# Two slices back to back in TensorE's step, scores two tiles ahead, outputs in the keys' bank

**Profile.** How to read it: one execution, slowest core, us unless ns; L and a number is a source line. 1 busy time by engine, 2 the same in 40 slices (tenths; PEclk the granted TensorE clock), 3 DMA queues, 4 the chain that set the end, 5 groups by cost and what they waited for, 6 DMA issues and landing times.

```text
span 1224.7 us, 24996 instructions
## 1 busy us (share of the span) xinstructions
PE 1199.5 (98%) x8335; PEld 1067.0 (87%) x8335; DVE 783.1 (64%) x2340; ACT 551.2 (45%) x1361; POOL 597.3 (49%) x543
## 2 busy tenths in 40 slices
PE   7999999999999999999999999999999999999998
PEld 6788788887887998899899899898898998998997
DVE  7999989989998238867454454454453453453553
ACT  5887777877777354241231332331331322322420
POOL 4777767767767344732623614615515416416310
PEclk9999999999999999999999999999999999999999
DMA  6967463854544632202202202202102101012002
GB/s 171 338 203 297 180 227 111 273 201 154 217 156 199 260 153 70 69 1 69 69 1 69 69 0 69 69 0 69 61 8 69 46 22 69 21 47 69 0 0 77
DMA packets 72943, 130.25 MB, mean 106 GB/s; under 512 B 42016, under 2 KB 42016, under 8 KB 63648
## 3 DMA queue, kind: packets, MB, share of 16 engines
q1 hardware_dynamic: 71648, 128.98, 30.1%
q10 hardware_dynamic: 1216, 0.30, 0.1%
HBM read 110.12 MB, written 19.14 MB: 106 GB/s over the span
## 4 chain that ended last, share of the span: by engine, by line
PE 83%; ACT 5%; DVE 4%; issue 4%; POOL 3%; ACTq 0%; DVEq 0%; POOLq 0%
PE banks L512 24%; PE banks L514 24%; PE banks L513 24%; PE banks L583 3%; PE banks L548 2%; PE banks L669 2%; PE banks L557 2%; POOL g_lo L1393 1%; ACT probs L812 1%; PE banks L574 1%; DVE upper_left L1073 1%; DVE stats L1062 1%; POOL probs L1435 1%; ACT pT L837 1%; PE banks L597 1%
## 5 line engine op out<-in xcount | busy, mean ns | idle before, releaser
L1408 POOL TENSOR_TENSOR w_lo<-wu_raw,w_hi 128x512 fp32r<-128x512 f32 x64 | 82.7, 1304 | 381.1 <-ACT w_hi L915 381.1
L512 PE MATMUL banks<-xo_lo,w_hi 128*128 128x288 f32 x896 | 266.1, 297 | 1.4 <-DVE xo_lo L1163 1.3
L513 PE MATMUL banks<-xo_hi,w_lo 128*128 128x288 f32 x896 | 264.4, 295 | 0.0
L514 PE MATMUL banks<-xo_hi,w_hi 128*128 128x288 f32 x896 | 263.5, 294 | 0.0
L1317 DVE SCALAR_TENSOR_TENSOR x<-banks,plan_e,x 128x512 f32<-128x512 f32 x126 | 94.6, 751 | 239.2 <-PE banks L514 237.9
L512 PE MATMUL banks<-wd_lo,h_hi 128*128 128x512 f32 x576 | 224.9, 390 | 0.0
L514 PE MATMUL banks<-wd_hi,h_hi 128*128 128x512 f32 x576 | 224.5, 390 | 0.0
L513 PE MATMUL banks<-wd_hi,h_lo 128*128 128x512 f32 x576 | 224.4, 390 | 0.0
L1234 DVE TENSOR_TENSOR parts_f<-banks,parts_f 128x288 f32<-128x288 f32 x320 | 145.3, 456 | 73.2 <-PE banks L514 70.6
L987 ACT ACTIVATE h_hi<-parts_f 128x288 fp32r<-128x288 f32 x192 | 84.9, 445 | 236.9 <-DVE parts_f L1234 236.9
L512 PEld LDWEIGHTS banks<-xo_lo,w_hi 128*128 128x128 f32 x896 | 168.0, 187 | 4.3 <-issue 1.7
(11 more groups left out here) (128 smaller groups left out, 2450.6 us busy)
## 6 DMA issues: line engine op xcount, KB each, us to landing
wu_raw<-in_moe_w_dram SPq DMA_DIRECT2D x32, 512.0 KB, 4.0
wd_raw<-in_moe_w_dram SPq DMA_DIRECT2D x32, 512.0 KB, 4.1
wu_hi<-kept_up_hi SPq DMA_DIRECT2D x14, 1024.0 KB, 5.0
wu_lo<-kept_up_lo SPq DMA_DIRECT2D x14, 1024.0 KB, 7.3
wd_hi<-kept_down_hi SPq DMA_DIRECT2D x14, 1024.0 KB, 5.5
wd_lo<-kept_down_lo SPq DMA_DIRECT2D x14, 1024.0 KB, 7.9
q_nat<-in_q_dram SPq DMA_DIRECT2D x60, 72.0 KB, 2.9
wu_raw<-in_moe_w_in_dram SPq DMA_DIRECT2D x8, 512.0 KB, 5.3
```

Source lines behind the costliest of these rows:

```text
L512: pe.matmul(to, a_hi, b_lo, start=first, stop=False, skip_group_check=added)
L513: pe.matmul(to, a_lo, b_hi, start=False, stop=False, skip_group_check=added)
L514: return pe.matmul(to, a_hi, b_hi, start=False, stop=last, skip_group_check=added)
L1408: pool.tensor_tensor(w1_lo[:, i], w1_operand(i), w1_hi[:, i].bitcast(F32), ALU.subtract).then_inc(lo_split["up"], 1)
```

**Starting point.**

- Median of 3 runs: 1226.57 us (1226.24 to 1228.52)
- Profiled execution, its own time: 1226.48 us
- Its span in the profile: 1224.7 us
- PE (matmuls) busy: 1199.5 us, 98%
- PEld (weight loads) busy: 1067.0 us, 87%
- DVE busy: 783.1 us, 64%
- ACT busy: 551.2 us, 45%
- POOL busy: 597.3 us, 49%

**Reference program.**

```python
def _attn_ref(q, k, v):                      # (2, 8, 576, 64)
    scores = scale * np.matmul(q, k.transpose(0, 1, 3, 2))
    kth = np.partition(scores, -32, axis=-1)[..., -32:-31]
    scores = np.where(scores >= kth, scores, -1000000000.0)
    scores = scores - np.max(scores, axis=-1, keepdims=True)
    attn = np.exp(scores)
    attn = attn / (np.sum(attn, axis=-1, keepdims=True) + 1e-09)
    return np.matmul(attn, v)

def _moe_ref(x, w_in, w_out):                # x (1152, 512), d_ff 2048
    h = x @ w_in
    return (h * (1.0 / (1.0 + np.exp(-h)))) @ w_out

def _moe2_ref(x, w_gate, w1, w2):            # 8 experts, all of them on all tokens
    ...                                      # P: softmax of x @ w_gate, 8 rounds of row and column scaling
    for e in range(8):
        out += P[:, e:e + 1] * (np.maximum(x @ w1[e], 0.0) @ w2[e])
```

**Change tried.** TensorE's step becomes: slice, transposes of the next head, slice, values of tile `step - 3`, spread sums, transposes of the probabilities of `step - 2`, scores of `step + 2` (they were those of `step + 1`). The values' product is written to the bank of the transposed keys, in the columns behind them, and no more to the second bank of the transposed probabilities. ScalarE's list is reordered, and VectorE scales a tile's output one step later, at an earlier place of its step.

```diff
@@ transpose_probs, weigh_values, spread_sums (TensorE)
-                need(pe, o_copied, units_by(tile - 1))
...
+                pe.wait_ge(kq_ready, heads_by(tile + 5))
...
-                                last = pe.matmul(ps_t[D * j:D * (j + 1), 1, XO + REST * pp:XO + REST * (pp + 1)],
+                                last = pe.matmul(ps_kq[D * j:D * (j + 1), 0, RO + REST * pp:RO + REST * (pp + 1)],
...
-                            last = pe.matmul(ps_t[D * j:D * (j + 1), 1, XO:XO + P],
+                            last = pe.matmul(ps_kq[D * j:D * (j + 1), 0, RO:RO + P],
...
-                pe.wait_ge(kq_ready, heads_by(tile + 4))
+                pe.wait_ge(kq_ready, heads_by(tile + 5))
@@ TensorE's steps
             transpose_head(1, 0)
+            scores_of(1)
             for step in STEPS:
                 silu_slice(slice_at(step, 0))
+                transpose_head(head_at(step + 2), units_by(step - 4))
+                silu_slice(slice_at(step, 1))
                 if step < NT + FIRST_SLICE:
-                    keep_clock(ps_m[:, 1, 0:P], 4)
-                if step + 1 < ALL:
-                    scores_of(step + 1)
-                if values_last(step):
-                    silu_slice(slice_at(step, 1))
+                    keep_clock(ps_m[:, 1, 0:P], 10)
                 if 0 <= step - 3 < ALL:
                     weigh_values(step - 3)
-                if 0 <= step - 3 < ALL:
                     spread_sums(step - 3)
-                if not values_last(step):
-                    silu_slice(slice_at(step, 1))
-                if step < NT + FIRST_SLICE:
-                    keep_clock(ps_m[:, 1, 0:P], 6)
                 if 0 <= step - 2 < ALL:
                     transpose_probs(step - 2)
-                transpose_head(head_at(step + 2), units_by(step - 3))
+                if step + 2 < ALL:
+                    scores_of(step + 2)
@@ copy_output (ScalarE): reads ps_kq[:, 0, RO:...] in place of ps_t[:, 1, XO:...]
@@ ScalarE's steps
                     copy_pT(step - 3)
-                g_high(slice_at(step - 1, 0))
+                if step + 1 < ALL:
+                    copy_scores(step + 1)
+                if not low_early(step):
+                    g_high(slice_at(step - 1, 0))
+                g_high(slice_at(step - 1, 1))
                 if step % NT == 3 and NT <= step < ALL + NT:
                     split_output(step // NT - 1, 2)
                 take_slice(slice_at(step, 0))
-                if step + 1 < ALL:
-                    copy_scores(step + 1)
+                copy_kq(head_at(step + 2))
                 if 0 <= step - 3 < ALL:
                     widen_inverse(step - 3)
                 if 0 <= step - 2 < ALL:
                     exp_scores(step - 2)
                 if 0 <= step - 1 < ALL:
                     scale_max(step - 1)
-                g_high(slice_at(step - 1, 1))
+                if 0 <= step - 2 < ALL:
+                    guard_sum(step - 2)
+                take_slice(slice_at(step, 1))
+                if step < ALL + 22:
+                    split_pieces(pieces_at(step, 0))
                 if 0 <= step - 3 < ALL:
                     copy_output(step - 3)
-                if 0 <= step - 2 < ALL:
-                    guard_sum(step - 2)
-                if step < ALL + 22:
-                    split_pieces(pieces_at(step, 0))
                 if 0 <= step - 1 < ALL:
                     penalise(step - 1)
+                if low_early(step + 1):
+                    g_high(slice_at(step, 0))
                 if step < ALL + 22:
                     split_pieces(pieces_at(step, 1))
-                take_slice(slice_at(step, 1))
-                copy_kq(head_at(step + 2))
@@ VectorE's steps
                     invert_sum(step - 3)
+                if 0 <= step - 4 < ALL:
+                    scale_output(step - 4)
...
-                if 0 <= step - 3 < ALL:
-                    scale_output(step - 3)
@@ GpSimd's steps
-                if NT <= step < ALL:
-                    sum_pairs(step)
                 if low_early(step):
                     g_low(slice_at(step - 1, 0))
                 if NT <= step < ALL:
+                    sum_pairs(step)
                     take_upper(step)
```

More of the change, by code:

```diff
@@ L145, in split_at @@
     return SPLITS.get(step)
-def values_last(step):
-    return step == ALL + 2
 def taken_early(step):
@@ L327, in build @@
         ps_sums = ps_gate[:, LT:LT + E]
-        XO, RO = P, QT
+        RO = QT
         idented, made = sem("idented"), sem("made")
@@ L848, in copy_output @@
                     act.copy(xt_f32[:, 2 * h:2 * h + 2, 2 * P:QT],
-                             ps_t[:, 1, XO:XO + 2 * REST].rearrange("p (c n) -> p c n", c=2)).then_inc(o_copied, 1)
+                             ps_kq[:, 0, RO:RO + 2 * REST].rearrange("p (c n) -> p c n", c=2)).then_inc(o_copied, 1)
                 else:
                     need(act, xt_lo_done, KD * (tile // NT - 1) + h // 2 + 1)
-                    act.copy(xt_f32[:, h // 2, P * r:P * (r + 1)], ps_t[:, 1, XO:XO + P]).then_inc(o_copied, 1)
+                    act.copy(xt_f32[:, h // 2, P * r:P * (r + 1)], ps_kq[:, 0, RO:RO + P]).then_inc(o_copied, 1)
             def split_output(qr, a):
```

**Predicted.** TensorE and VectorE, both nearly full in the 72 steps with tiles, were taken as the bound. VectorE's 8 us, TensorE following, gave 8 us for 55 steps, about 10 us for all 72: 1216.5 us, range 1206 to 1230 us.

**Effect.** Run time stayed within half a per cent, up by 0.38%.

| | before | after |
|---|---|---|
| Median | 1226.74 us (1226.24 to 1228.52, 6 runs) | 1232.01 us (1231.29 to 1232.91, 6 runs) |
| Ratio after to before | | 1.0038, 95% interval 1.0027 to 1.0049 |
| Profiled execution, its own time | 1226.48 us | 1232.16 us |
| Span | 1224.7 us | 1230.4 us |

The change makes the kernel slower, by 5.3 us. Where the time went is read from the starts of GpSimd's subtraction `probs <- scores, probs`, one per tile, in the two timelines; the last column is worked out from them and the spans.

A forecast was written before the change was run, and what follows sets the result against it.

The forecast's parts named there:

- the prediction had 8: Forecast gain for the 55 steps of the stretch from 80 to 380 us: 8 us.
- TensorE and VectorE are both nearly full, so a gain must take time from both lists.: 72 steps with tiles, about the first 380 us: of 60 us TensorE busy 58.1 to 58.4, VectorE 55.9 to 57.4.
- 8 us of its 18 for certain: VectorE's waits, 80 to 380 us: of about 18 us, the copied scores' 5.2 and copied output's 3.1 should go.
- With both slices together, one change per step goes.: TensorE's changes between kinds of work, where no head lies between slices; with covered waits about 17 of 34 us.
- The scaling comes a step later, so its wait goes.: VectorE's wait for the copied output, 3.1 us from 80 to 380 us, was to vanish.
- The waits of values and scores are covered by the slices.: TensorE's waits for copied probabilities (9.9 us) and queries (2.3 us) were to be covered by the slices ahead.
- the tanh's wait: VectorE's 9.3 us wait for a slice's tanh, 80 to 380 us, was to stay in part, with no clear side.
- The way to the other side: Values wait for key and query copies behind a tanh; new 0.2 us wait in 72 steps, 1241 us; slower by over 0.2%: 0.14.

**Why the prediction was wrong.**

It forecast 1216.5 us, 10 us faster; measured were 1232.0 us, 5.3 us slower.

**The main cause.** The change puts TensorE's values product behind both slices and leaves ScalarE's penalty of the next tile behind the copy of that product. ScalarE works its list in order, so the penalty waits for the values though its own input is there (threshold at 207.20 us, penalty at 209.17 us in the tile looked at). Behind it come GpSimd's subtraction (1.42 us), the copy of the scores for which that frees a slot (0.64 us), then the copies of keys and queries and the exponential, for which TensorE's transposes wait 6.5 us from 80 to 380 us; the transposes delay the next values: a ring over the lists of TensorE, ScalarE and GpSimd. Shown by its removal: with the penalty ahead of the output's copy, and nothing else edited, the kernel took 1226.2 us, and the tiles in the steps with slices took 288.0 us in place of 294.8 (before the change: 291.0). So the penalty's place cost 6.8 us in these steps, and the rest of the new order gains 3.0 us there, where the prediction had 8. With the copy of the scores alone moved behind the first tanh and the copies of keys and queries the changed kernel took 1229.7 us, though TensorE's wait for the exponential did not shrink (6.9 us).

**"TensorE and VectorE are both nearly full, so a gain must take time from both lists."** True of the busy shares, which hardly moved. But full lists on two engines were read as the only bound. The chain through the less full ones, ScalarE and GpSimd (76 to 81% and 67 to 75% busy in the two stretches of 60 us that were read), was put at nothing, and that is what the new order made longer: ScalarE's copy of the output waits 15.9 us for the values where it waited for nothing, and GpSimd's wait for the penalty grew from 70.8 to 91.9 us. This is the step that failed. The term of the sum that it made wrong is VectorE's "8 us of its 18 for certain": its listed waits grew from 19.3 to 21.5 us.

**"With both slices together, one change per step goes."** Wrong. TensorE's idle time without a wait, before the weight loads of slices, values and scores, is 7.4, 7.8 and 8.1 us from 80 to 380 us, and was 7.1, 8.9 and 6.2. The trace shows that it isn't the change between slices and other work that costs: the transposes of the probabilities follow a slice with no gap. It is the change of the tile of TensorE's array that an instruction uses, 0.16 to 0.17 us into the scores (64x128) or values (128x64) and out of the values, and 0.38 to 0.39 us behind the scores. Weight loads of the kernel before (start us, us):

```profile
218.19 0.30 PEld L548 LDWEIGHTS banks<-kT,qT 64*128 64x128 f32 x4 [0.17 <-issue]
218.88 0.85 PEld L583 LDWEIGHTS banks<-pT,v_nat 128*64 128x64 f32 x16 [0.39 <-issue]
219.91 0.19 PEld L583 LDWEIGHTS banks<-pT,v_nat 64*64 64x64 f32 x4 [0.17 <-issue]
220.27 0.14 PEld L597 LDWEIGHTS banks<-ident,inverse 128*128 128x128 f32 x1 [0.17 <-issue]
221.90 0.39 PEld L557 LDWEIGHTS banks<-ident,probs 128*128 128x128 f32 x3
```

and of the kernel after:

```profile
224.89 0.85 PEld L578 LDWEIGHTS banks<-pT,v_nat 128*64 128x64 f32 x16 [0.16 <-issue]
225.91 0.19 PEld L578 LDWEIGHTS banks<-pT,v_nat 64*64 64x64 f32 x4 [0.17 <-issue]
226.28 0.14 PEld L592 LDWEIGHTS banks<-ident,inverse 128*128 128x128 f32 x1 [0.17 <-issue]
226.34 0.58 PEld L551 LDWEIGHTS banks<-ident,probs 128*128 128x128 f32 x5
227.08 0.30 PEld L543 LDWEIGHTS banks<-kT,qT 64*128 64x128 f32 x4 [0.17 <-issue]
```

Before, scores and values stood side by side and shared one gap (0.39 us); after, each has its own, which adds 0.16 us in each of the 10 steps of a quarter that have values, some 6 us over the four quarters as an estimate. All such idle time from 80 to 380 us grew from 32.2 to 39.1 us, and with the penalty ahead of the output's copy it is still 38.7 us. So this loss is not what that swap took back; what it costs by itself no run shows. The Trainium skill, TensorEngine Tiling (Array Packing), section Key Properties, states that changing the tiling mode drains TensorE; the gaps at each such change, and none between slices and transposes, agree with it.

**"The scaling comes a step later, so its wait goes."** It grew from 3.5 to 14.6 us in the trace (both shapes of output), because the scaling also went to an early place of VectorE's step, while the copy it needs had become late. Still it is a gain: with the scaling put back the changed kernel took 1235.7 us, 3.7 us more, most of it in the first quarter.

**"The waits of values and scores are covered by the slices."** Right: the 9.9 us for the copied probabilities and the 2.3 us for the copied queries are gone. So is the tanh's wait, all 9.3 us of it. They were paid back as waits for the exponential (11.1 us before the transposes' weight loads, where it was 1.6) and for the output.

**The way to the other side** was named in part: the values behind a copy in ScalarE's list. It was priced at 1241 us, and put on the wrong link: for the copied queries TensorE waits 0.4 us from 80 to 380 us.

**What stays open.** 2.8 of the 5.7 us of span are lost up to tile 18 (1.15 at the start, 1.6 in the first quarter), and 0.85 us are won behind the last tile. The 1.15 us at the start are not traced to the new order: the scores of tile 0, up to which TensorE has the same instructions in both kernels, took 1.33 us in place of 0.76 and those of tile 1 as well, so VectorE began tile 1 1.14 us later and from there waited for nothing up to the first threshold. The changed kernel and three of its variants show the 1.33 us in their one profile each, the kernel before, two variants of it and the variant with the fillers behind the scores show 0.76; why is open. Of the first quarter's 1.6 us a wait of 0.7 us for a load of queries is seen at 70.56 us, together with waits for the exponential; the swap of penalty and copy didn't help there (91.4 us in place of 90.5), and nothing was run that isolates it.

**What to carry to other kernels.**

When a product is moved later in one engine's list, look in every other engine's list for what stands behind its consumer: an instruction whose input is long there waits with it, and the wait travels round. The right order of two such instructions belongs to the rest of the order: the same swap gained 5.8 us with the change and cost 21.4 us without it, where by the waits the output's bank and its scaling were urgent. And count the gaps between kinds of work one by one from the timeline, with the tile shapes beside them, before giving a price to bringing two together. When a start comes later, compare the records that stand ahead of the first edited instruction before naming the edit as the reason.

**What the hardware showed that was not expected.**

- On TensorE, going from 32-bit reduced-precision slices to 32-bit transposes shows no gap between weight loads (both 128x128), while every change of the tile that was read shows 0.16 to 0.17 us, and 0.38 to 0.39 us lie between the scores' last weight load and the next load of whatever follows.
- With the ten fillers ahead of the values the granted clock was 1.00 from 20 to 40 us, with the same ten behind the scores 0.91. There TensorE stood idle 1.55 and 1.70 us before the transposes at 22.18 and 28.26 us, and from 30 to 32 us the granted clock was 0.50, the level of 1.2 GHz: the ten fillers (twenty records) that began at 29.64 us took 4.12 us, where those before took 2.50.
- The changed kernel shows the slow pace with no low clock in the records: from 9.7 to 15 us a tile's scores (four records) took 1.33 us and ten fillers (twenty records) 3.99 us with a granted clock of 1.00, where such groups take 0.76 and 2.42 to 2.50 us later on. In the kernel with the fillers behind the scores the same 1.33 us were taken at 11.91 us, where its records have 0.50.
